# Attention staged by tiles of 128 queries instead of half tiles, with one first query transfer and a longer warm-up

**Trace summary.** One profiled execution on the slowest core, in us unless ns is written; L12 is line 12 of the kernel. 1 busy time (PEld: TensorE's weight loads), 2 busy tenths in 40 slices (PEclk: granted clock), 3 DMA queues, 4 the chain that ended last, 5 costly groups with the idle time before them and its releaser, 6 DMA issues.

```text
span 506.1 us, 11506 instructions
## 1 busy us (share of the span) xinstructions
PE 493.4 (97%) x4029; PEld 434.0 (86%) x4029; DVE 352.1 (70%) x1045; ACT 215.1 (43%) x578; POOL 222.3 (44%) x292
## 2 busy tenths in 40 slices
PE   7899999999999999999999999999999999999995
PEld 4677777988998999989999899998899998999983
DVE  5899899646633788745888448884478864588842
ACT  5899899646524222334222342223422233322222
POOL 4879999843322233324333343333423332433333
PEclk9999999999999999999999999999999999999999
DMA  8377776930000200021000210002010002100021
GB/s 302 95 220 234 231 246 198 329 133 0 1 1 15 111 1 1 1 62 62 0 0 0 62 62 0 0 0 62 0 62 0 0 6 56 64 1 2 0 65 66
DMA packets 19294, 34.80 MB, mean 69 GB/s; under 512 B 2721, under 2 KB 3745, under 8 KB 19249
## 3 DMA queue, kind: packets, MB, share of 16 engines
q1 hardware_dynamic: 18304, 33.35, 20.7%
q10 hardware_dynamic: 432, 0.79, 0.5%
q0 software_dynamic: 512, 0.08, 0.1%
HBM read 25.47 MB, written 8.74 MB: 68 GB/s over the span
## 4 chain that ended last, share of the span: by engine, by line
PE 94%; DMA 2%; POOL 1%; DVE 1%; issue 1%; SPq 1%; ACT 0%; DVEq 0%; ACTq 0%
PE bank L1113 14%; PE bank L1115 13%; PE bank L1114 13%; PE bank L1217 13%; PE bank L1218 13%; PE bank L1216 13%; PE both L1170 6%; PE bank L1146 5%; PE bank L1135 4%; DMA cst<-in_cst 1%; DMA bias_late<-in_base 1%; POOL probs L448 0%; POOL bias_late L438 0%; SPq L306 0%; SPq L311 0%
## 5 line engine op out<-in xcount | busy, mean ns | idle before, releaser
L504 POOL TENSOR_TENSOR g_hl<-g_tmp,g_hl 128x384 fp32r<-128x384 f32 x96 | 119.4, 1243 | 259.7 <-ACT g_hl L649 245.5
L643 ACT ACTIVATE g_tmp<-g_tmp 128x384 f32<-128x384 f32 x96 | 50.3, 524 | 209.9 <-DVE g_tmp L931 209.9
L1113 PE MATMUL bank<-xt_h,win_h 128*128 128x384 f32 x384 | 130.0, 339 | 0.4 <-issue 0.4
L1115 PE MATMUL bank<-xt_h,win_l 128*128 128x384 f32 x384 | 129.5, 337 | 0.0
L1114 PE MATMUL bank<-xt_l,win_h 128*128 128x384 f32 x384 | 128.9, 336 | 0.0
L1218 PE MATMUL bank<-wout_h,g_hl 128*128 128x512 f32 x288 | 113.6, 395 | 0.0
L1217 PE MATMUL bank<-wout_l,g_hl 128*128 128x512 f32 x288 | 113.5, 394 | 0.0
L1216 PE MATMUL bank<-wout_h,g_hl 128*128 128x512 f32 x288 | 112.6, 391 | 0.0
L931 DVE TENSOR_SCALAR g_tmp<-bank 128x384 f32<-128x384 f32 x96 | 53.0, 552 | 72.4 <-PE bank L1115 71.6
L842 DVE CUSTOM_DVE_ANT_0 both<-x_rows_sb,gates 128x512 f32<-128x512 f32 x90 | 96.6, 1114 | 0.0
L936 DVE TENSOR_TENSOR g_tmp<-bank,g_tmp 128x384 f32<-128x384 f32 x96 | 53.6, 558 | 50.7 <-ACT g_tmp L643 50.7
(11 more groups left out here) (85 smaller groups left out, 444.5 us busy)
## 6 DMA issues: line engine op xcount, KB each, us to landing
v_sb<-in_v SPq DMA_DIRECT2D x18, 256.0 KB, 3.1
q_sb<-in_q SPq DMA_DIRECT2D x17, 256.0 KB, 3.4
x_rows<-x_rows_sb SPq DMA_DIRECT2D x5, 769.5 KB, 5.7
k_sb<-in_k SPq DMA_DIRECT2D x15, 256.0 KB, 4.5
out<-x_rows_sb SPq DMA_DIRECT2D x5, 768.0 KB, 3.6
gates<-in_gs_rows SPq DMA_DIRECT2D x3, 768.0 KB, 4.4
win_raw<-in_w_in SPq DMA_DIRECT2D x8, 256.0 KB, 4.6
wout_raw<-in_w_out SPq DMA_DIRECT2D x8, 256.0 KB, 4.3
```

Source lines behind the costliest of these rows:

```text
L504: nc.gpsimd.tensor_tensor(g_hl[:, f % 4, 1, :], g_tmp[:, f % 2, :], g_hl[:, f % 4, 0, :].bitcast(F32), ALU.subtract).then_inc(s["g_lo"], 1)
L1113: pe.matmul(dst, ah, bh, start=(i == 0), stop=False)
L1115: last = pe.matmul(dst, al, bh, start=False, stop=end)
```

**Starting point.**

| what | value |
|---|---|
| time, median of 3 runs | 506.84 us (506.79 to 508.59) |
| the profiled execution: time, span in the profile | 507.7 us, 506.1 us |
| busy of the span: TensorE (PE), VectorE (DVE), ScalarE (ACT), GpSimd (POOL) | 97%, 70%, 43%, 44% |
| busy in the 20 us from 60 to 80 us: PE, DVE, ACT, POOL | 20.00, 19.18, 19.15, 19.18 us |
| exponentials (L597), 128x192 each | 144 of 446 ns |
| ScalarE's copies of turned probabilities (L605), 128x384 each, from 40 to 60 us | 9 of 471 ns |
| GpSimd's scaling (L448), 128x192 each | 144 of 430 ns |
| TensorE's share of the chain that ended last | 94% |

**Task.**

```python
scores = q @ k.transpose(0, 1, 3, 2) / np.sqrt(64)        # q, k, v: 4 x 8 heads x 576 x 64
mask = (rel >= 0) & (rel < 128)                            # rel = query position - key position
scores = np.where(mask, scores - slopes * abs(rel), -1e9)
attn = np.exp(scores - scores.max(-1))
x = (attn / (attn.sum(-1) + 1e-9)) @ v                     # -> 2304 x 512
h = x @ w_in                                               # 512 x 2048
g = np.where(h >= 1, h, np.where(h <= -1, 0, (h + 1) ** 2 / 4))
x = g @ w_out                                              # 2048 x 512
...                                                        # the expert layer on x
```

**Modification.** The attention's steps become whole tiles: 18 steps of two halves. TensorE does the scores of both halves, then mixes the values of the tile three back, then turns the tile two back. The twelve 128x128 results of one turning are packed into three full banks of 512 columns, of which the third is a bank that the scores of odd halves use too. ScalarE copies the first bank, VectorE the second, and the third goes to ScalarE for even tiles and to VectorE for odd ones, at the start of the next step. VectorE copies the mixed values of a whole tile at once. Buffers: `probs` has six halves instead of four, `probsT` holds one tile as one row of columns, `v_sb` lies elsewhere, and for that the last load of `w_out` waits for the last mixing. The first tile's queries come in one transfer of 256 KB instead of two of 128 KB. The warm-up has 28 matmuls of ones instead of 20, and ten more stand behind the first two halves of scores.

```diff
-T_BACK, PV_BACK, MIX_BACK = 3, 4, 5
-PZ = 4
+T_BACK, V_BACK = 2, 3
+REST = 2
+PZ = 6
-WARM = 20
+WARM, WARM_ON = 28, 10
...
-        SCORES, TURN, MIXED = (bank[0:2], bank[2:4]), bank[4:6], bank[6:8]
+        SCORES, TURN, MIXED = (bank[0:2], bank[2:4]), (bank[4], bank[5], bank[3]), bank[6:8]
...
+        def turned_bank(u, i, eng):
+            if i < REST:
+                after(eng, s["pv_done"], QUADS * (2 * u - 1 + i))
+            else:
+                after(eng, s["pv_done"], QUADS * 2 * u)
+            return probsT[:, DM * i:DM * i + DM], TURN[i][:, :]
...
-            load_queries(sp, 0, 0, PAIRS, "qk_first")
+            load_queries(sp, 0, 0, KD, "qk_first")
             sp.dma_start(bias_start[:, 0, 0, :], base_d[:, 0, :]).then_inc(s["base_first"], 16)
-            load_queries(sp, 0, PAIRS, KD, "q_second")
...
+            sp.wait_ge(s["pv_done"], QUADS * NG)
             load_weights(3, "out")
-            sp.wait_ge(s["pv_done"], QUADS * NG)
...
 # ScalarE
             def attention(i):
-                g, turned = stage(i, 0), stage(i, T_BACK)
-                for h in range(HG):
-                    if g is not None:
-                        exps(g, h)
-                    if h == 0 and turned is not None:
-                        turned_out(turned)
+                t, turned, rest = stage(i, 0), stage(i, T_BACK), stage(i, T_BACK + 1)
+                if rest is not None and rest % 2 == 0:
+                    turned_rest(rest)
+                for half in range(2):
+                    for h in range(HG):
+                        if t is not None:
+                            exps(2 * t + half, h)
+                        if half == 1 and h == 0 and turned is not None:
+                            turned_first(turned)
...
 # VectorE
             def attention(i):
-                g, done, turned, mixed = (stage(i, lag) for lag in (0, 1, T_BACK, MIX_BACK))
+                t, before, mixed, turned, rest = (stage(i, lag) for lag in (0, 1, V_BACK, T_BACK, T_BACK + 1))
+                if rest is not None and rest % 2 == 1:
+                    turned_rest(rest)
+                for h in range(HG):
+                    if h == PAIRS and before is not None:
+                        denominators(2 * before + 1)
+                    shift(2 * t, h)
+                for h in range(HG):
+                    shift(2 * t + 1, h)
+                    if t == 0 and h == 0:
+                        first_denominators()
                 if mixed is not None:
                     mixed_out(mixed)
-                if g is not None:
-                    for h in range(HG):
-                        shift(g, h)
-                        if g == 1 and h == 0:
-                            first_denominators()
-                if done is not None:
-                    denominators(done)
+                denominators(2 * t)
                 if turned is not None:
-                    turned_out(turned)
+                    turned_second(turned)
...
 # TensorE
             def scores(g):
...
                 after(pe, s["shifted"], HG * (g - 1))
+                if half == 1:
+                    after(pe, s["pt_rest"], t - T_BACK)
...
+            def turn(u):
+                for n in range(2 * PAIRS * KB):
+                    half, m, b = n // (PAIRS * KB), n // KB % PAIRS, KB - 1 - n % KB
+                    i, o = P * n // DM, P * n % DM
+                    if n % (PAIRS * KB) == 0:
+                        pe.wait_ge(s["scaled"], HG * (2 * u + half + 1))
+                    if o == 0:
+                        after(pe, s[("pt_first", "pt_second", "pt_rest")[i]], u)
+                    if i == REST and o == 0:
+                        pe.wait_ge(s["shifted"], HG * min(2 * (u + T_BACK) + 2, NG))
+                    end = pe.transpose(TURN[i][:, o:o + P], probs[:, (2 * u + half) % PZ, m, b].rearrange("p r n -> p (r n)"), ident)
+                    if o + P == DM:
+                        end.then_inc(s["pt_done"], 1)
...
             def attention(i):
-                g, turned, mixed = stage(i, 0), stage(i, T_BACK), stage(i, PV_BACK)
-                if g is not None:
-                    scores(g)
+                t, mixed, turned = stage(i, 0), stage(i, V_BACK), stage(i, T_BACK)
+                scores(2 * t)
+                scores(2 * t + 1)
+                if t == 0:
+                    keep_warm(WARM_ON)
+                if mixed is not None:
+                    mix(2 * mixed)
+                    mix(2 * mixed + 1)
                 if turned is not None:
                     turn(turned)
-                if mixed is not None:
-                    mix(mixed)
...
-            for i in range(NG):
+            for i in range(NT):
                 attention(i)
             for f in range(BEGUN):
                 first_product(0, f)
+                if f < V_BACK:
+                    mix(2 * (NT - V_BACK + f))
+                    mix(2 * (NT - V_BACK + f) + 1)
                 if f < T_BACK:
-                    turn(NG - T_BACK + f)
-                mix(NG - PV_BACK + f)
+                    turn(NT - T_BACK + f)
```

More of the change, by code:

```diff
@@ L173, in build @@
         bias_late, _, place = at("bias_late", [P, 2, H, KW], F32, place)
-        probsT, _, place = at("probsT", [P, 2, PAIRS, KB * P], F32, place)
+        probsT, _, place = at("probsT", [P, 2 * PAIRS * KB * P], F32, place)
+        v_sb, _, place = at("v_sb", [P, VR, BLOCKS, HG * D], F32, place)
         assert place <= A_W + 16 * CHUNK
@@ L180, in build @@
         probs, _, place = at("probs", [P, PZ, PAIRS, KB, 2, HQ], F32, A_GS + 2 * 4 * CT)
-        assert HG * KW == 2 * CT and place == A_ROWS + 2 * 4 * CT
-        v_sb, _, place = at("v_sb", [P, VR, BLOCKS, HG * D], F32, place)
-        assert place <= A_G_END
+        assert HG * KW == 2 * CT and place <= A_G_END
         def probs_of(g, h):
@@ L247, in build @@
         names = """ones_set no_keys bias_first cst_rest eps_set first_upper dve_passed pool_passed cst_in rest_in const_done empties
-            qk_in0 qk_in1 qk_in2 qk_in3 qk_in4 qk_in5 qk_in6 qk_in7 qk_first q_second v_in0 v_in1 v_in2 v_in3 base_first base_rest base_seam bias_done
-            scores_done shifted exp_done den_step den_first scaled pt_done pt_act pt_dve pv_done xt_copied
+            qk_in0 qk_in1 qk_in2 qk_in3 qk_in4 qk_in5 qk_in6 qk_in7 qk_first v_in0 v_in1 v_in2 v_in3 base_first base_rest base_seam bias_done
+            scores_done shifted exp_done den_step den_first scaled pt_done pt_first pt_second pt_rest pv_done xt_copied
             win_in0 win_in1 win_in2 win_in3 wout_in0 wout_in1 wout_in2 wout_in3 w_hi w_hi_early w_lo_early w_lo xt_split_h xt_split_l
@@ L276, in stage @@
         def stage(i, lag):
-            return i - lag if 0 <= i - lag < NG else None
+            return i - lag if 0 <= i - lag < NT else None
+        def turned_bank(u, i, eng):
[4 more added lines that the diff above has]
+            return probsT[:, DM * i:DM * i + DM], TURN[i][:, :]
         DOUBLES = (1, 2, 4)
@@ L598, in exps, with turned_first, turned_rest @@
                                      accum_out=sums[:, g % PZ, h, 0:1]).then_inc(s["exp_done"], 1)
[L600 to L605, removed]
-            def attention(i):
-                g, turned = stage(i, 0), stage(i, T_BACK)
-                for h in range(HG):
-                    if g is not None:
-                        exps(g, h)
-                    if h == 0 and turned is not None:
-                        turned_out(turned)
+            def turned_first(u):
+                act.wait_ge(s["pt_done"], (REST + 1) * u + 1)
+                out, turned = turned_bank(u, 0, act)
+                nc.scalar.activation(out, turned, ACT.Copy).then_inc(s["pt_first"], 1)
+            def turned_rest(u):
+                act.wait_ge(s["pt_done"], (REST + 1) * (u + 1))
+                out, turned = turned_bank(u, REST, act)
+                nc.scalar.activation(out, turned, ACT.Copy).then_inc(s["pt_rest"], 1)
+            def attention(i):
+                t, turned, rest = stage(i, 0), stage(i, T_BACK), stage(i, T_BACK + 1)
[7 more added lines that the diff above has]
+                            turned_first(turned)
             def split_upper(c, half):
@@ L670, in _ @@
                 load_keys(act, t, 0, KD, f"qk_in{t}" if t else "qk_first")
-            for i in range(NG):
-                if i == NG - 12:
+            for i in range(NT):
+                if i == NT - 6:
                     act.wait_ge(s["list_written"], 16)
@@ L677, in _ @@
                 if f < T_BACK:
-                    turned_out(NG - T_BACK + f)
+                    turned_first(NT - T_BACK + f)
+                    if (NT - T_BACK + f) % 2 == 0:
+                        turned_rest(NT - T_BACK + f)
                 if f == BEGUN - 1:
@@ L766, in shift @@
                     dve.wait_ge(s["scores_done"], QUADS * (g + 1))
-                    after(dve, s["pt_done"], 2 * (g - PZ + 1))
+                    if g >= PZ:
```

(59 more changed lines are left out.)

**Forecast.** TensorE was taken to bound the attention, with VectorE, ScalarE and GpSimd close behind. From 506.8 us, 2.8 for shorter tiles and 0.6 at the start came off, giving 503.4 us, range 499.8 to 507.2.

**Outcome.** Change in run time: +2.3%.

The changed kernel takes 518.62 us (518.09 to 520.1, 6 runs) where the kernel before takes 508.05 us (506.79 to 510.04, 6 runs) beside it: 1.0227 times the time, 95% interval 1.0202 to 1.0252, or 10.6 us more. The profiled execution has a span of 517.4 us against 506.1 us. The first second-layer matmul of the dense layer, where the attention is over, starts at 115.72 us in place of 104.36, so the whole loss of 11.3 us in the spans arises before it.

The account below looks back on a forecast made before the run.

Parts of the forecast that it names:

- TensorE's pauses at the change of array shape: TensorE's switches between 64x64 quarters and 128x128 transposes: pauses halved, 0.45 us less per tile, leaving TensorE about 4.1 us.
- half the gain goes to waits on the third bank: Attention steps: TensorE waits for copies of the bank shared with odd scores; 4.55 us a tile, 2.8 us saved over 18.
- The strongest way to the other side: Attention: shared-bank copies and late query loads give 4.9 us a tile, 510 us; slower by over 0.5% had chance 0.14.
- Loads released later: Queries loaded two tiles ahead, released only after the later mixing, come late; part of the 510 us case.
- The start brings 0.6 us: Kernel start: one query transfer and longer warm-up bring early scores forward by perhaps 0.6 us; bias loading and GpSimd hold the rest.
- The longer leftover: End of attention: the leftover turning and mixing is longer but the same TensorE work, costing nothing more.

**Why the prediction was wrong.**

The forecast was 503.4 us, within 499.8 to 507.2 us, and faster; the kernel became slower, 518.62 against 508.05 us. **The main cause is that each whole-tile step became a closed chain across the engines: TensorE waits for a copy of turned probabilities that stands, in ScalarE's fixed order, behind the exponentials of the tile whose scores TensorE has just made, or, in VectorE's order, behind another such copy.** In a quiet stretch a tile takes 5.05 us in place of 4.58, though no engine has more than about 4.5 us of work in it (at most 17.77 us busy of 20); in the twelve tiles between half steps 11 and 35 this adds 5.5 us. The number that shows it: in a variant in which the third part of the turning no longer shares a bank with the scores, moving ScalarE's copy ahead of one exponential of 0.44 us, with nothing else touched, cut the step from 5.07 to 4.72 us and the gap to the kernel before from 6.7 to 1.2 us. With the bank shared as in the change, moving ScalarE's copy of the third part ahead of two exponentials cut the steps with that copy by 0.88 us, while those with VectorE's grew by 0.48, and the gap went from 5.9 to 2.4 us. Both variants also waited later for the constants, of which the fourth point tells.

- *TensorE's pauses at the change of array shape are halved, and it needs about 4.1 us a tile.* Right: without the waits for copies two steps hold 8.35 us of TensorE's time, 4.17 us a tile. The Trainium skill, "TensorEngine Tiling (Array Packing)", section "Key Properties", says that changing the tiling mode drains TensorE. The traces have pauses between weight loads that fit this, 0.28 us into the 128x128 transposes and 0.17 us out of them before; after, 0.06 us into them and 0.17 us out.
- *With VectorE and ScalarE at 4.3 to 4.4 us, half the gain goes to waits on the third bank: 4.55 us a tile.* This step failed: a quiet tile took 5.05 us. The work was sized rightly (copies of 0.68 us, 1.71 us a tile), but a step was taken to cost the load of its busiest engine plus a little. Busy shares fell from over 95% on every engine to at most 89% while the time grew: nothing was full, each engine waited for another. Before, ScalarE's copy stood behind one exponential of its step and VectorE's at its end, and TensorE needed them only in its next turning, so its own 2.29 us a half step remained the longest chain. After, ScalarE's copies stand behind five and eight exponentials, and in every other step VectorE's third copy of 0.68 us stands behind its second. The Trainium skill, "TensorE: Matmul & The Clock Gate", in its table at the head, says that the queues of ScalarE and VectorE are strictly first in, first out. The traces agree: a copy whose data were ready by about 64.0 us, when the turning's matmuls ended, began at 64.97 us behind two exponentials.
- *The strongest way to the other side was the shared bank at 4.9 us a tile, 510 us.* The direction was right and the reason only half. Putting the third part into a bank of the turning itself ended the sharing, but then TensorE waits within the turning for ScalarE's first copy, and the time was 513.3 us where the kernel with sharing, and the same constants edit, took 513.2. So the sharing as such is not the cost; where TensorE waits for a copy within the step, the copy's place in the order sets the price. No run gave the turning a third bank that nothing else uses.
- *Loads released later were named for the queries alone.* Missed: the constants queue behind values that wait for the mixing. They were issued at 22.56 us instead of 19.84, VectorE waited 3.71 us instead of 1.86, TensorE paused 4.17 us, and the granted clock was 0.91 over the 20 us around it, one tile's mixing taking 2.86 us instead of 1.55. The wait stood in the trace of the kernel before and was not read. Asking for the constants two tiles later took 4.6 us off the changed kernel's gap and 2.1 us off the time of the kernel before, so 2.6 us of the loss are the change's.
- *The start brings 0.6 us, since early scores take 1.5 us for 16 matmuls instead of 0.82.* Neither shown nor ruled out. The row it was read from, 3.01 us for 32 matmuls, covers the second and third half steps and holds a wait of 0.51 us for queries, so it was not speed alone. In the trace of the kernel before with only the new start the early scores came 0.64 us sooner, but the lead was lost again ahead of the dense layer, and the ratio of the whole times, 1.0004 (0.9982 to 1.0026), leaves room for 0.6 us and for nothing.
- *The longer leftover is the same TensorE work and costs nothing.* This failed too, by 2.6 us, read from the traces: from the last scores to the dense layer's first second-layer matmul it is 19.50 us instead of 16.91. Half a tile's turning and one tile's mixing more are left over. They would be free only if TensorE had used the time earlier, and it spent that time waiting. The variant with steps of 4.72 us shows the same: beside the kernel before with the same constants edit it is 0.6 us behind at the last tile's scores and 2.9 us behind at that matmul.

Of the 10.6 us, the constants explain about 2.6 by the runs, the longer steps 5.5 by the traces, and the leftover 2.6 by the traces. Moving ScalarE's copy within the shared banks gave back 3.6 of the 5.5; what VectorE's copy has in the rest, and what the start gave, were not separated. Since the three come from different runs and traces, that they add up to 10.7 is no proof.

**What to carry to other kernels.**

In a software pipeline, walk the loop before summing loads: from an engine's output through every engine's fixed order to the wait that lets that engine go on, counting each instruction that stands ahead of the one waited for. A larger step saves handovers but puts more instructions ahead of each copy, so place what another engine waits for as early in the order as its data allow, and move that one instruction before changing banks or engines. A one-time load waited for in the middle of a pipeline belongs behind the point where it is surely there: this alone made the kernel before 0.42% faster (ratio 0.9958, 0.9945 to 0.9972).

**What the runs showed of the hardware.**

The granted clock fell after a single pause of 4.17 us in the middle of dense work. The 64 mixing matmuls behind it took 2.86 us instead of 1.55, about half speed; the turning behind that was almost at its usual time (1.75 against 1.53 us), so the stretch of low clock was short. In the Trainium skill, "TensorE: Matmul & The Clock Gate", section "Part 1: The HAM clock gate", the clock has two levels, 1.2 and 2.4 GHz. The trace agrees: the granted clock was 1.00 from 24 to 27 us, 0.50 from 28 to 31 us and 1.00 again from 32 us, with 0.88 and 0.92 in the two microseconds in which it changed. In the kernel before, TensorE paused for 1.85 us at the same place, and the granted clock stayed at 1.00.

The start did not become certain with the longer warm-up: with the same warm-up the first 32 score weight loads took 1.21 us in three traces of whole-tile kernels, 1.82 us in one and 2.25 us in three. The granted clock reads 1.00 from 4 to 8 us in all of them, so it does not tell them apart, and the reason stays open.
